# Norms as split fp32r matmuls, and inverse roots of later tiles on four token columns through DRAM

**Profiler page.** How to read it: one execution, slowest core, us unless ns; L and a number is a source line. 1 busy time by engine, 2 the same in 40 slices (tenths; PEclk the granted TensorE clock), 3 DMA queues, 4 the chain that set the end, 5 groups by cost and what they waited for, 6 DMA issues and landing times.

```text
span 970.8 us, 23913 instructions
## 1 busy us (share of the span) xinstructions
PE 949.8 (98%) x9426; PEld 789.3 (81%) x9426; DVE 666.2 (69%) x1074; ACT 404.6 (42%) x853; POOL 550.3 (57%) x441
## 2 busy tenths in 40 slices
PE   6989999999999999999999999999999999999998
PEld 4989988888888888888888888778888778888887
DVE  6887667576857756675425967788677799577670
ACT  5544333234333433433343545445633346344423
POOL 7798866566666666466242406688516788211134
PEclk9999999999999999999999999999999999999999
DMA  7654443435434343533242436443154341344201
GB/s 263 243 164 139 142 140 113 162 125 175 176 125 152 135 152 102 191 134 114 84 158 60 174 138 215 141 163 108 48 213 175 130 163 55 103 179 163 82 1 66
DMA packets 51360, 135.12 MB, mean 139 GB/s; under 512 B 7409, under 2 KB 10929, under 8 KB 51249
## 3 DMA queue, kind: packets, MB, share of 16 engines
q1 hardware_dynamic: 51248, 133.58, 39.7%
HBM read 107.30 MB, written 25.17 MB: 136 GB/s over the span
## 4 chain that ended last, share of the span: by engine, by line
PE 82%; POOL 7%; issue 5%; DVE 3%; DMA 1%; ACT 1%; SPq 0%; DVEq 0%; POOLq 0%; ACTq 0%
PE ps_down L954 8%; PE ps_down L955 7%; PE ps_down L956 7%; PE ps_val L954 6%; PE ps_val L955 6%; PE ps_val L956 6%; PE ps_gate L954 6%; PE ps_gate L955 6%; PE ps_gate L956 6%; PE ps_level L1063 4%; PE ps_level L1268 3%; PE ps_level L1270 3%; PE ps_level L1269 3%; PE ps_val L1268 1%; PE ps_val L1270 1%
## 5 line engine op out<-in xcount | busy, mean ns | idle before, releaser
L2068 POOL TENSOR_TENSOR h_lo<-h_raw,h_hi 128x512 fp32r<-128x512 f32 (+1 forms) x84 | 112.3, 1338 | 208.1 <-ACT h_hi L1380 199.3
L954 PE MATMUL ps_down<-h_hi,down_hi 128*128 128x512 f32 (+1 forms) x360 | 135.4, 376 | 0.8 <-POOL h_lo L2068 0.8
L955 PE MATMUL ps_down<-h_hi,down_lo 128*128 128x512 f32 (+1 forms) x360 | 132.6, 368 | 0.0
L956 PE MATMUL ps_down<-h_lo,down_hi 128*128 128x512 f32 (+1 forms) x360 | 132.6, 368 | 0.0
L1667 DVE TENSOR_TENSOR h_raw<-h_raw,ps_val 128x512 f32<-128x512 f32 (+1 forms) x84 | 51.1, 608 | 90.7 <-PE ps_val L956 88.6
L1380 ACT ACTIVATE h_hi<-h_raw 128x512 fp32r<-128x512 f32 (+1 forms) x84 | 48.0, 571 | 139.9 <-DVE h_raw L1667 139.9
L954 PE MATMUL ps_gate<-x_hi,up_weights 128*128 128x512 f32 (+1 forms) x252 | 94.5, 375 | 0.0
L954 PE MATMUL ps_val<-x_hi,up_weights 128*128 128x512 f32 (+1 forms) x249 | 90.4, 363 | 1.7 <-ACT y_last L1426 1.7
L955 PE MATMUL ps_gate<-x_hi,up_weights 128*128 128x512 f32 (+1 forms) x252 | 91.6, 363 | 0.0
L956 PE MATMUL ps_gate<-x_lo,up_weights 128*128 128x512 f32 (+1 forms) x252 | 91.6, 363 | 0.0
L955 PE MATMUL ps_val<-x_hi,up_weights 128*128 128x512 f32 (+1 forms) x249 | 90.1, 362 | 0.0
(11 more groups left out here) (296 smaller groups left out, 2366.2 us busy)
## 6 DMA issues: line engine op xcount, KB each, us to landing
ring<-sums_dram SPq DMA_DIRECT2D x72, 640.0 KB, 4.9
r_block<-in_r_blk_dram SPq DMA_DIRECT2D x22, 768.0 KB, 4.9
chunk_in<-in_a_t_dram SPq DMA_DIRECT2D x24, 512.0 KB, 3.7
chunk_in<-in_a_n_dram SPq DMA_DIRECT2D x22, 384.0 KB, 4.5
sums_dram<-sum_lo SPq DMA_DIRECT2D x24, 320.0 KB, 3.0
staging<-in_weights_dram SPq DMA_DIRECT2D x18, 384.0 KB, 4.0
raw<-in_blocks_dram SPq DMA_DIRECT2D x8, 576.0 KB, 5.9
sums_dram<-sum_hi SPq DMA_DIRECT2D x12, 320.0 KB, 2.4
```

The lines of the kernel that those rows point to most:

```text
L954: nc.tensor.matmul(dst, w_hi, x_h, start=first, stop=False)
L955: nc.tensor.matmul(dst, w_lo, x_h, start=False, stop=False)
L956: return nc.tensor.matmul(dst, w_hi, x_l, start=False, stop=last)
L2068: nc.gpsimd.tensor_tensor(h_lo[:, f % 3, 0:WIDTH[t]], h_raw[:, f % 2, 0:WIDTH[t]], h_hi[:, f % 3, 0:WIDTH[t]].bitcast(F32), ALU.subtract). ...
```

**Old kernel.**

- time, median of 3: 974.12 us (974.12 to 974.64)
- profiled execution, its time: 972.65 us
- its span in the profile: 970.8 us
- TensorE (PE) busy: 949.8 us, 98%
- weight loads (PEld) busy: 789.3 us, 81%
- VectorE (DVE) busy: 666.2 us, 69%
- GpSimd (POOL) busy: 550.3 us, 57%
- ScalarE (ACT) busy: 404.6 us, 42%
- mean granted TensorE clock: 0.993
- GpSimd subtraction 128x512, L2068: 84 of them, mean 1338 ns
- distance between starts of ordinary 128x512 matmuls, second layer: 0.23 us
- share of PE in the chain that ended last: 82%

**Task.**

```python
def _moe2_ref(x, w_gate, w_val, w_out, rms_g):        # x: 3072 x 384, d_ff 1536
    rms = np.sqrt(np.mean(x * x, axis=-1, keepdims=True) + 1e-06)
    xn = x / rms * rms_g
    g = xn @ w_gate
    silu = g * (1.0 / (1.0 + np.exp(-g)))
    val = xn @ w_val
    return (silu * val @ w_out).astype(np.float32)
```

**Change tried.** Norms: ScalarE copies the summed squares to fp32r (the high half), GpSimd subtracts that from them (the low half), and TensorE sums both with two fp32r matmuls by ones, accumulated in one bank, in place of one fp32 matmul. Inverse roots of tiles 2 to 5: ScalarE copies one row from the bank, a DMA turns it to 128 x 4, VectorE makes the first guess and GpSimd the Newton steps there, and the result goes to DRAM and back, broadcast. The places of the steps move with it.

```diff
-NORM_AT = (8, 9)
-INVERSE_AT = (12, 12)
+NORM_AT = (9, 10)
+INVERSE_AT = (13, 13)
 NORM_X_AT = (16, 17)
...
 SQUARE_STEP = (((0, 22), (0, 24), (0, 27)), ((2, 4), (2, 5), (2, 10)))
-NORM_STEP = ((1, 5), (2, 14))
-NORM_X = ((2, 0), (3, 6))
+SPLIT_SQUARES = ((0, 28), (2, 11))
+NORM_STEP = ((1, 5), (2, 15))
+NORM_X = ((2, 0), (3, 2))
+GUESS = ((1, 13), (2, 24))
+TURN = (6 + 2, 2 * 6 + 4)
...
-        ones = over("ones", [P, P], F32, "pow_nat")
+        ones = over("ones", [P, P], F32R, "pow_nat")
+        squares_hi = over("squares_hi", [P, TOK], F32R, "chunk_in", (2 * FREED + 1) * TOK)
+        squares_lo = over("squares_lo", [P, TOK], F32R, "chunk_in", 2 * FREED * TOK)
+        squares_hi1 = over("squares_hi1", [P, TOK], F32R, "chunk_in", (FREED - 1) * TOK)
+        squares_lo1 = over("squares_lo1", [P, TOK], F32R, "chunk_in", (FREED - 2) * TOK)
...
+        def squares_of(k):
...
+            return (squares_hi1[:, :], squares_lo1[:, :]) if k == 1 else (squares_hi[:, :], squares_lo[:, :])
...
                 sp.dma_start(norm_of(k)[0], inverse_dram[k].unsqueeze(0).broadcast_to([P, TOK])).then_inc(inverse_in[k], 16)
...
+            def turn_later(k):
+                sp.wait_ge(row_copied, k + 1)
+                sp.dma_start(turned(k)[:, 0, :], norm_of(k)[1][0:1, :].rearrange("o (p j) -> o p j", j=TOK // P))\
+                  .then_inc(turned_later, 16)
...
+            def spread_later(k):
+                sp.wait_ge(newton, 12 * (k - 1))
+                sp.dma_start(inverse_dram[k].rearrange("(p j) -> p j", j=TOK // P), turned(k)[:, 1, :]).then_inc(inverse_stored, 16)
+                sp.wait_ge(inverse_stored, 16 * (k + 1))
+                sp.dma_start(norm_of(k)[0], inverse_dram[k].unsqueeze(0).broadcast_to([P, TOK])).then_inc(inverse_later, 16)
...
                         load_x2(2 * r + 3)
+                    for n in range(2):
+                        if g % GROUPS == TURN[n] and r + 1 < ROUNDS:
+                            turn_later(2 * r + 2 + n)
                     if r and g % GROUPS == 8:
...
                         store(LAST)
+                    for n in range(2):
+                        if g % GROUPS == TURN[n] and r + 1 < ROUNDS:
+                            spread_later(2 * r + 2 + n)
                     if g + RING < ROUNDS * GROUPS:
...
                     pe.wait_ge(part_added, adds(k // 2 - 1, k % 2, STEPS - 1))
-                nc.tensor.matmul(place, ones[:, :], norm_of(k)[0], start=True, stop=True).then_inc(norm_summed, 1)
+                pe.wait_ge(squares_lo_done, k + 1)
+                hi, lo = squares_of(k)
+                nc.tensor.matmul(place, ones[:, :], hi, start=True, stop=False, skip_group_check=True)
+                nc.tensor.matmul(place, ones[:, :], lo, start=False, stop=True, skip_group_check=True)\
+                  .then_inc(norm_summed, 1)
...
-                                pe.wait_ge(norm_step, (2 * r + q - 2) * 3 + 1)
+                                pe.wait_ge(row_copied, 2 * r + q + 1)
                         elif r == 0:
...
                 act.wait_ge(norm_summed, k + 1)
-                nc.scalar.activation(norm_of(k)[1][0:1, :], bank[6 + k][0:1, :], ACT.Copy).then_inc(row_copied, 1)
+                place = bank[6 + k] if k < 2 else bank[BANKS[k // 2 - 1][1 + k % 2][4]]
+                nc.scalar.activation(norm_of(k)[1][0:1, :], place[0:1, :], ACT.Copy).then_inc(row_copied, 1)
...
                 nc.scalar.activation(norm_of(k)[1 if kt else 0], x2_in[k % 2][:, kt, :], ACT.Square).then_inc(squared[k % 2], 1)
...
+            def split_squares(k):
...
+                act.wait_ge(sq_added[k % 2], k // 2 * 2 + 2)
+                nc.scalar.activation(squares_of(k)[0], norm_of(k)[0], ACT.Copy).then_inc(squares_hi_done, 1)
...
                             for kt in range(KT):
-                                if s == NORM_AT[k] - (5, 5, 2)[kt]:
+                                if s == NORM_AT[k] - (6, 6, 3)[kt]:
                                     square(k, kt)
...
                                 copy_row(k)
+                        for k in range(2):
+                            if s == NORM_AT[k] - 1:
+                                split_squares(k)
                         for i, p in enumerate(MADE):
...
                             copy_part(r, q, s)
+                        for n in range(2):
+                            if r + 1 < ROUNDS and NORM_STEP[n] == (q, s - 1):
+                                copy_row(2 * r + 2 + n)
                         for out in SILU_AT:
...
                                     square(2 * r + 2 + n, kt)
+                            if r + 1 < ROUNDS and (q, s) == SPLIT_SQUARES[n]:
+                                split_squares(2 * r + 2 + n)
                         for m in range(KT):
...
-            def norm(k):
...
-                def chain(ins, n):
-                    ins.then_inc(norm_step, 1)
-                    dve.wait_ge(norm_step, 3 * (k - 2) + n)
...
-                a, b, half = norm_of(k)
-                dve.wait_ge(norm_summed, k + 1)
-                chain(nc.vector.tensor_scalar(half, bank[BANKS[k // 2 - 1][1 + k % 2][4]], 0.5 / DM, 0.5e-6, ALU.mult, ALU.add), 1)
-                chain(nc.vector.tensor_scalar(a.bitcast(I32), half.bitcast(I32), 1, None, ALU.logical_shift_right), 2)
-                chain(nc.vector.tensor_scalar(a.bitcast(I32), a.bitcast(I32), -1.0, float(0x5F3759DF - 0x400000), ALU.mult, ALU.add), 3)
+            def guess(k):
...
+                half, y, z = turned(k)[:, 0, :], turned(k)[:, 1, :], turned(k)[:, 2, :]
+                dve.wait_ge(turned_later, 16 * (k - 1))
+                nc.vector.tensor_scalar(half, half, 0.5 / DM, 0.5e-6, ALU.mult, ALU.add).then_inc(guess_step, 1)
+                dve.wait_ge(guess_step, 3 * (k - 2) + 1)
+                nc.vector.tensor_scalar(y.bitcast(I32), half.bitcast(I32), 1, None, ALU.logical_shift_right).then_inc(guess_step, 1)
+                dve.wait_ge(guess_step, 3 * (k - 2) + 2)
+                nc.vector.tensor_scalar(y.bitcast(I32), y.bitcast(I32), -1.0, float(0x5F3759DF - 0x400000), ALU.mult, ALU.add)\
+                  .then_inc(guess_step, 1)
...
                 else:
-                    dve.wait_ge(newton, 12 * (k - 1))
+                    dve.wait_ge(inverse_later, 16 * (k - 1))
                 for kt in range(KT):
...
                         for n in range(2):
-                            if r + 1 < ROUNDS and NORM_STEP[n] == (q, s - 1):
-                                norm(2 * r + 2 + n)
+                            if r + 1 < ROUNDS and GUESS[n] == (q, s):
+                                guess(2 * r + 2 + n)
                             if r + 1 < ROUNDS and NORM_X[n] == (q, s):
...
-            def newton_step(k, i, part):
...
-                a, b, half = norm_of(k)
-                n = 12 * (k - 2) + 4 * i + 2 * part
-                if part == 0:
-                    pool.wait_ge(norm_step, 3 * (k - 2) + 3)
-                    reach(pool, newton, n)
-                    nc.gpsimd.tensor_tensor(b, a, a, ALU.mult).then_inc(newton, 1)
-                    pool.wait_ge(newton, n + 1)
-                    nc.gpsimd.tensor_tensor(b, b, half, ALU.mult).then_inc(newton, 1)
-                else:
-                    pool.wait_ge(newton, n)
-                    nc.gpsimd.tensor_tensor(b, one_half[:, :].broadcast_to([P, TOK]), b, ALU.subtract).then_inc(newton, 1)
-                    pool.wait_ge(newton, n + 1)
-                    nc.gpsimd.tensor_tensor(a, a, b, ALU.mult).then_inc(newton, 1)
+            def low_squares(k):
+                pool.wait_ge(squares_hi_done, k + 1)
+                hi, lo = squares_of(k)
+                nc.gpsimd.tensor_tensor(lo, norm_of(k)[0], hi.bitcast(F32), ALU.subtract)\
+                  .then_inc(squares_lo_done, 1)
...
+            def newton_step(k, i):
...
+                half, y, z = turned(k)[:, 0, :], turned(k)[:, 1, :], turned(k)[:, 2, :]
+                n = 12 * (k - 2) + 4 * i
+                if i == 0:
+                    pool.wait_ge(guess_step, 3 * (k - 2) + 3)
+                reach(pool, newton, n)
+                nc.gpsimd.tensor_tensor(z, y, y, ALU.mult).then_inc(newton, 1)
+                pool.wait_ge(newton, n + 1)
+                nc.gpsimd.tensor_tensor(z, z, half, ALU.mult).then_inc(newton, 1)
+                pool.wait_ge(newton, n + 2)
+                nc.gpsimd.tensor_tensor(z, one_half[:, :].broadcast_to([P, TOK // P]), z, ALU.subtract).then_inc(newton, 1)
+                pool.wait_ge(newton, n + 3)
+                nc.gpsimd.tensor_tensor(y, y, z, ALU.mult).then_inc(newton, 1)
...
                     for k in range(2):
-                        if t == LAST and s == NORM_AT[k] - 4:
+                        if t == LAST and s == NORM_AT[k] - 5:
                             add_squares(k, 1)
+                        if t == LAST and s == NORM_AT[k] - 2:
+                            add_squares(k, 2)
```

(22 more changed lines are left out.)

**After the run.** Change in run time: +0.62%.

The changed kernel takes 980.7 us (977.6 to 981.97, six runs) where before takes 974.12 us (972.59 to 974.64, six runs): a ratio of 1.0062, 95% interval 1.0044 to 1.0080, so slower by 0.6%. The profiled execution has a span of 979.9 us against 970.8.

A forecast was written before the change was run, and what follows sets the result against it. TensorE was taken to bound the second feed-forward. From 974.1 us, 5.1 us saved at six norms and 1.1 us added for TensorE waits gave 970.1 us, range 967.5 to 974.0.

The forecast's parts named there:

- the one for TensorE's waits: All new TensorE waits, from low halves, the second tile's inverse and the later first two norms, taken as 1.1 us.
- TensorE bounds the second layer, so its microseconds count in full: Second feed-forward: TensorE busy 39.38 of 40 us in 640:680, so a TensorE microsecond removed counts nearly in full.
- A norm costs 1.3 us, a split one 0.46, so six save 5.1 us: Six norms: one fp32 matmul costs 1.3 us, two fp32r matmuls 0.46; gain about 0.85 x 6 = 5.1 us.
- The first two norms come a slot later, towards a normalization that waits anyway: First two norms: a slot later than before, towards a normalization already waiting for its broadcast; no separate size given.
- One step later just about covers the lower half in the rounds: Lower half adds a ScalarE copy and GpSimd subtraction, 2 us before the norm; one step later just about covers that.
- VectorE will wait 1 to 3 us for the inverse of the second tile, twice, mostly hidden: At the second tile's normalization, placed four steps earlier, VectorE waits 1 to 3 us for the inverse, twice, mostly hidden.
- the way to the other side: Transfers land some 5 us late, TensorE stalls 3 to 4 us in each round: about 976 us; chance of slower 0.11.
- 2.0 us or more per transfer: Second tile's inverse chain, from row copy through turn, guess, Newton, store and broadcast: each transfer takes 2.0 us or more.
- Part of the 0.6 us that TensorE idles near 650 us may go: In 640:680, without Newton runs beside VectorE products of up to 1.78 us, part of TensorE's 0.6 us idle may go.

**Why the prediction was wrong.**

The prediction was 970.1 us, faster; the change took 980.7 us where before takes 974.12. The main cause of the slowdown is the placing of the new work, not its amount: TensorE waits 3.1 us for the low halves of the first two norms and about 3 us in each of two rounds behind the row and the inverse of the second tile, which come too late. The term of the sum that failed most is the one for TensorE's waits: 1.1 us were taken, 8.9 us came, and a stretch at half the TensorE clock behind one of them cost 1.7 us more. The gain of 5.1 us was too large as well. With both mended (the first two norms as before; the turned row's transfer and the guess earlier), the same idea took 968.15 us where before took 972.32, ratio 0.9964 (0.9949 to 0.9978).

- **"TensorE bounds the second layer, so its microseconds count in full": right.** All gains and losses of TensorE time stood in the end time. The same matmuls found in both traces show the change 7.4 us behind before from 500 us to the end (6.8 in a second profile of it).
- **"A norm costs 1.3 us, a split one 0.46, so six save 5.1 us": mis-sized.** The 1.3 us were read at one norm of a second tile, and it held a wait. There the change did save 0.84 us, but at a norm of a first tile without a wait only about 0.4. And of the 0.84 us, 0.47 came with the place and not with the split: with one fp32 matmul kept, one step later than before, the same norm gained 0.47 us. The split itself is worth about 0.4 us per norm. The four norms of the rounds save 2 x 0.84 + 2 x 0.4 = 2.5 us; the first two lose.
- **"The first two norms come a slot later, towards a normalization that waits anyway": the step that failed first.** (A slot is a place in the fixed order of the last tile of the first layer.) It looked at what follows the norm and not at what it waits for. The lower half adds a ScalarE copy and a 1.26 us GpSimd subtraction in front of it; the copy stood behind work that waited for VectorE, and TensorE waited 1.43 and 1.66 us. The net loss there is 2.75 us. With these two norms alone as before, it is 0.0.
- **"One step later just about covers the lower half in the rounds": right.** In no kernel with split norms does TensorE wait for a low half in the rounds.
- **"VectorE will wait 1 to 3 us for the inverse of the second tile, twice, mostly hidden": wrong in the last word, and this cost most.** In the first round it waited 0.5 us for the turned row and 3.74 us for the inverse, and TensorE waited 0.94 and 2.16 us behind it. It wasn't hidden because the normalization now stood in front of two VectorE products that free rooms for ScalarE's copies, on which TensorE's next product depends. With the normalization alone four steps later VectorE still waited 2.50 us, TensorE no longer waited behind it, and the lag after 500 us fell from 7.4 to 1.3 us. The prediction named this as the way to the other side, at 3 to 4 us per round and 976 us; with the first two norms on top the time went beyond it.
- **What made the inverse late was mis-priced: a queue in order, and transfers behind large loads.** The row was ready at 633.9 us, its transfer issued at 637.2, because SyncE's order had the load of a ring slot before it, and that load waits for TensorE to leave the slot. The Trainium skill ("DMA: Bandwidth & Descriptors", Anatomy of one DMA — SWDGE (gpsimd) path) says that a semaphore wait happens on the issuing sequencer and not on the DMA engines. The section is on transfers that GpSimd issues; by the same rule everything behind a waiting load of SyncE waits too, and the trace agrees: two positions earlier the transfer left at 632.44, at the end of the row copy at 632.42. "2.0 us or more per transfer" was too low besides: the turn of the row landed 4.8 us after its issue, right behind two loads of 640 KB, the store took 1.8 and the broadcast 5.4 us, 12 us in all. With the transfer and the guess both earlier the turn took 1.9 us, the whole left time enough, and VectorE waited 0.3 and 0.5 us for the inverse; with the transfer alone moved, 0.3 and 1.7 us of stall stayed.
- **Not foreseen: the clock.** After the first round's stall TensorE ran 3.4 us at 1.2 GHz, which costs 3.4 / 2 = 1.7 us; it shows as 2.8 us lost in that stretch against 1.0 in the same stretch of the next round. In both profiles of the change it was there; with the normalization moved or the transfer and guess early, it was gone.
- **"Part of the 0.6 us that TensorE idles near 650 us may go": right, and too small.** TensorE's two gaps there were 0.78 and 0.62 us between starts instead of 0.23, so 0.94 us could go. Without the wide Newton steps VectorE's products there take 0.68 us instead of 1.5 to 1.78, and each round gains 1.05 us wherever the inverse is in time; with the normalization at its old place, 0.7 and 0.9 us were gained even with VectorE waiting 2.50 us for the inverse in the first round. What the new place of the normalization adds to this was not measured apart. The prediction took its 1.78 us from the product at 647.07, which does not run beside Newton steps: they end at 646.59, and behind them GpSimd runs another subtraction of 128x512 (h_lo, at 646.56 us, 1.74 us long). The product before it (645.37, 1.77 us) does run beside them. The Trainium skill ("SBUF — State Buffer", Who interferes with whom) says that a VectorE instruction with two SBUF inputs contends with a GpSimd instruction that reads SBUF. The trace agrees: the slow products have two inputs in SBUF and run beside the Newton steps or that subtraction, while VectorE's additions from PSUM beside the Newton steps stay at 0.69 us.
- **Size of what is measured.** Before 500 us both kernels execute the same instructions, yet the traces there lie between 3.6 us ahead and 2.2 us behind one of before, whatever the kernel. Half-clock stretches of 3.4 to 10.2 us come and go there, but do not explain it alone: the kernel with the inverse roots alone had 17.0 us of them against 13.6 in before, and was 1.2 us ahead. Of the 6.6 us between the medians no part is shown to come from there: the two profiles of the change were 1.7 and 0.4 us behind at 500 us.

The account of the mended version (968.15 us), by the same matmuls found in both traces: -3.4 us after 500 us, of it 2 x 1.05 from VectorE's quicker products and 2 x 0.84 from the norms of the second tiles; the smaller terms (the norms of the first tiles, small stalls near 599 and 740 us, +0.2 us near each guess) about cancel.

**What to carry to other kernels.**

Before work is moved off a busy engine through a longer chain, list for each new wait what stands behind it in that engine's order: a wait of 2.5 us cost nothing behind two products, and 3.7 us in front of them cost TensorE 2.2 us. Price the queue that issues a transfer like an engine, with the waits of what stands before it; a small transfer issued behind large loads also lands behind them (4.8 us here, 1.9 us ahead of them). Read the cost of an operation at a place where it doesn't wait. When a second half is added to an input, look first at the instruction that waits for the input, then at what follows.

**What the runs showed of the hardware that was not expected.**

- Granted clock after a gap in TensorE's work: after gaps of 2.50 to 2.57 us between matmul starts in the first round the granted clock fell to 0.5, 1.2 GHz, for 3.4 us, each of the four times seen (the change in two profiles, the inverse roots alone, and the first two norms as before). It did not after gaps of 2.21 to 2.33 us at the same place of the second round, of 2.15 us at that place of the first round (the turn alone earlier), and of 2.29 us in the last tile of the first layer.
- GpSimd's operations on 128x4 take 0.20 us each and 0.28 us from start to start in a dependent chain; twelve take 3.3 us, where twelve on 128x512 took 15.7 us (630.92 to 646.59 in the trace of before).
- A turn of one row of 2 KB to 128 x 4 landed 1.9 us after its issue when no large load had been issued just ahead of it (632.44 to 634.39 in the kernel with turn and guess earlier), and 4.8 us after it when two of 640 KB had been issued 1.1 and 0.4 us ahead (637.16 to 641.93 in the change; the loads landed at 640.12 and 641.76). It was 1.9 and 4.7 us in the second round, too.
- The store of 2 KB to DRAM held the broadcast back 1.4 us (640.49 to 641.90), and the broadcast of 256 KB took 5.4 us to land.
